# Gate products of v placed by a new rule in the attention steps, and four constant products more

**Trace summary.** One profiled execution on the slowest core, in us unless ns is written; L12 is line 12 of the kernel. 1 busy time (PEld: TensorE's weight loads), 2 busy tenths in 40 slices (PEclk: granted clock), 3 DMA queues, 4 the chain that ended last, 5 costly groups with the idle time before them and its releaser, 6 DMA issues.

```text
span 620.5 us, 11332 instructions
## 1 busy us (share of the span) xinstructions
PE 580.2 (94%) x3873; PEld 533.9 (86%) x3874; DVE 421.7 (68%) x1124; ACT 318.6 (51%) x782; POOL 341.0 (55%) x416
## 2 busy tenths in 40 slices
PE   8999999993349999999999999999999999999996
PEld 5888888882229999999999999999999999999984
DVE  4769888978835776768985566747746646656663
ACT  4678778752305766767775444433534424424410
POOL 5122211210012502268886999997997898687623
PEclk9999999995559999999999999999999999999999
DMA  9994261415022776667663222313222323210102
GB/s 189 264 198 104 53 181 33 157 34 161 1 54 69 242 235 218 206 220 253 207 216 96 80 83 69 102 44 93 69 69 68 119 87 100 69 49 21 35 1 101
DMA packets 87667, 72.13 MB, mean 116 GB/s; under 512 B 39992, under 2 KB 74808, under 8 KB 87608
## 3 DMA queue, kind: packets, MB, share of 16 engines
q1 hardware_dynamic: 83360, 64.63, 35.6%
q0 software_dynamic: 1920, 6.29, 3.0%
q10 hardware_dynamic: 2328, 0.46, 0.4%
HBM read 65.08 MB, written 6.29 MB: 115 GB/s over the span
## 4 chain that ended last, share of the span: by engine, by line
PE 82%; DVE 8%; POOL 4%; ACT 2%; issue 2%; DMA 1%; DVEq 0%; SPq 0%; ACTq 0%; POOLq 0%
PE psum L1919 12%; PE psum L1998 9%; PE psum L2001 9%; PE psum L2000 9%; PE psum L1734 6%; PE psum L1920 5%; PE psum L1913 5%; PE psum L1914 5%; PE psum L1912 5%; PE psum L1692 4%; PE psum L1713 3%; PE psum L1669 2%; DVE above L1382 2%; PE psum L1758 1%; DVE w_lo L1126 1%
## 5 line engine op out<-in xcount | busy, mean ns | idle before, releaser
L794 POOL TENSOR_TENSOR w_lo<-w_raw,w_hi 128x512 fp32r<-128x512 f32 x96 | 109.6, 1174 | 24.1 <-ACT w_hi L1019 24.1
L1919 PE MATMUL psum<-h_hl,w_hi 128*128 128x384 f32 x256 | 75.4, 363 | 0.9 <-POOL w_lo L717 0.5
L1919 PE MATMUL psum<-x_hl,w_hi 128*128 128x384 f32 x256 | 73.5, 359 | 0.3 <-DVE x_hl L1517 0.3
L2000 PE MATMUL psum<-x_hl,w_hi 128*128 128x384 f32 x216 | 72.2, 334 | 0.0
L877 ACT ACTIVATE w_hi<-w_raw 128x1024 fp32r<-128x1024 f32 (+1 forms) x72 | 69.1, 960 | 0.1
L1126 DVE TENSOR_TENSOR w_lo<-w_raw,w_hi 128x1024 fp32r<-128x1024 f32 x44 | 65.1, 1479 | 0.0
L1645 DVE TENSOR_TENSOR o_acc<-psum,o_acc 128x512 f32<-128x512 f32 x60 | 41.2, 690 | 34.2 <-PE psum L1914 34.0
L1920 PE MATMUL psum<-h_hl,w_lo 128*128 128x192 f32 x256 | 64.1, 250 | 0.0
L1920 PE MATMUL psum<-x_hl,w_lo 128*128 128x192 f32 x256 | 64.1, 250 | 0.0
L1998 PE MATMUL psum<-x_hl,w_hi 128*128 128x384 f32 x168 | 56.3, 335 | 0.4 <-POOL w_lo L794 0.4
L1998 PE MATMUL psum<-t_first,w_hi 128*128 128x384 f32 x168 | 56.3, 335 | 0.0
(11 more groups left out here) (232 smaller groups left out, 1552.0 us busy)
## 6 DMA issues: line engine op xcount, KB each, us to landing
w_raw<-in_moe_w_dram SPq DMA_DIRECT2D x32, 1024.0 KB, 5.1
w_raw<-in_moe_w_a_dram SPq DMA_DIRECT2D x12, 512.0 KB, 3.7
w_raw<-in_moe_w_b_dram SPq DMA_DIRECT2D x12, 512.0 KB, 3.5
w_raw<-in_moe_w_out_dram SPq DMA_DIRECT2D x12, 512.0 KB
k_raw<-in_k_dram SPq DMA_DIRECT2D x16, 192.0 KB, 4.4
v_sb<-in_v_dram SPq DMA_DIRECT2D x16, 192.0 KB, 4.0
xs_scratch<-x_rows SPq DMA_DIRECT2D x8, 384.0 KB, 3.4
q_raw<-in_q_dram SPq DMA_DIRECT2D x14, 192.0 KB, 4.4
```

The source lines that it names most:

```text
L794: return nc.gpsimd.tensor_tensor(out_t, t, hi_t.bitcast(f32), ALU.subtract)
L1919: nc.tensor.matmul(bk[:, 0:2 * CAP], lhs_hi, rhs_both, start=first, stop=False)
L2000: nc.tensor.matmul(o, w_h, t_lo[:, t, :], start=False, stop=False, skip_group_check=True)
```

**Old kernel.**

- time, median of 3 runs: 621.74 us (620.62 to 623.20)
- the profiled execution: 622.22 us, span 620.5 us
- TensorE busy: 580.2 us, 94% of the span
- VectorE busy: 421.7 us, 68%
- ScalarE busy: 318.6 us, 51%
- GpSimd busy: 341.0 us, 55%
- chain that ended last, by engine: PE 82%, DVE 8%, POOL 4%, ACT 2%, issue 2%, DMA 1%
- granted TensorE clock, mean: 0.96 of full speed

**Task.**

```python
def reference(...):                       # cut to what matters
    keep = is_sink | in_window            # q, k, v: (2, 8, 768, 64)
    scores = np.where(keep, scale * q @ k.T, -1e9)
    a = exp(scores - max) / (sum + 1e-9)
    x = (a @ v), as rows of (1536, 512)
    logits = x @ w_gate                   # w_gate (512, 8)
    # tokens are given to experts by the sorted logits, 192 to each
    out[mask_e] = relu(x[mask_e] @ w1[e]) @ w2[e]
    return ((out @ w_a) * (out @ w_b)) @ w_out
```

**Modification.** The rule for the gate products of v is new. Before, `GATES_AT` listed them by hand: all seven products of pair 0 ahead of the first step, and those of the other pairs between 7 and 1 steps ahead of their pair's first step (bunched in steps 4 and 5 for pair 1). VectorE copied them in two batches for each pair, the first of three blocks and the sinks (four copies), the second of three blocks (two copies). Now `gates_at(t)` gives one block in each step, two steps ahead of the step in which that block is the own one, and the sinks' product beside block 0. Each product is copied by itself, with two copies of 8 columns for each head's side, so the copies go from 48 to 112 over the kernel while the products stay 56. Ahead of the first step stand three products instead of seven. The turning of v for a pair moves to the turns two ahead of and one behind the start of that same pair, so pair 7's two jobs now lie in turns 40 and 43, where there was none. GpSimd's wait for the sinks' gate sums follows. The start gets two constant products (128x512 bf16, results unused) more ahead of the first transposes, and two behind the first gate products.

```diff
@@ -330,12 +330,8 @@
                 elif g + 1 < PAIRS:
                     jobs += [(t - 1, 0, "k", g + 1, 0), (t, 0, "k", g + 1, 1),
                              (t + 2, 0, "q", g + 1, 0), (t + 3, 0, "q", g + 1, 1)]
-                if g == 0:
-                    jobs += [(t + 4, 0, "v", 1, 0), (t + 4, 1, "v", 1, 1)]
-                elif g == 1:
-                    jobs += [(t + 1, 0, "v", 2, 0), (t + 2, 1, "v", 2, 1)]
-                elif g + 1 < PAIRS:
-                    jobs += [(t - 2, 0, "v", g + 1, 0), (t + 1, 0, "v", g + 1, 1)]
+                if g > 0:
+                    jobs += [(t - 2, 0, "v", g, 0), (t + 1, 0, "v", g, 1)]
             return sorted(jobs)
 
         SIDES = len(side_list())
@@ -367,25 +363,24 @@
 
         SINKS_AT = {NBLK * g + NBLK - 1: g + 1 for g in range(PAIRS - 1)}
 
-        GATES_AT = {4: [(1, 0), (1, 1), (1, 2)], 5: [(1, NBLK), (1, 3), (1, 4), (1, 5)],
-                    7: [(2, 0), (2, 1)], 8: [(2, 2), (2, NBLK)], 9: [(2, 3)], 10: [(2, 4)], 11: [(2, 5)]}
-        for g in range(3, PAIRS):
-            for no, piece in enumerate((0, 1, 2, NBLK, 3, 4, 5)):
-                GATES_AT.setdefault(NBLK * g - 7 + no, []).append((g, piece))
-        GATES_KEPT = {}
-        for t, products in GATES_AT.items():
-            for g, piece in products:
-                if piece in (NBLK, NBLK - 1):
-                    GATES_KEPT.setdefault(t, []).append((g, 0 if piece == NBLK else 1))
-
-        def value_gates(pr, half):
-
-            return [v_sb[:, pr, 3 * half:3 * half + 3, at:at + E] for at in (0, PW - E)]
-
-        def sink_gates(g):
+        def gates_at(t):
+
+            g, i = divmod(t + 2, NBLK)
+            if g == PAIRS:
+                return []
+            return [(g, i)] + ([(g, NBLK)] if i == 0 else [])
+
+
+        def gates_home(g, piece):
 
             b, pr = divmod(g, NPAIR)
-            return [sink_raw[:, b, pr, at:at + E] for at in (0, PW - E)]
+            tile = sink_raw[:, b, pr, :] if piece == NBLK else v_sb[:, pr, piece, :]
+            return [tile[:, at:at + E] for at in (0, PW - E)]
+
+        def gates_sum(piece):
+
+            at = 2 * PW + 2 * E * piece
+            return bank[6][0:SINK_ROWS if piece == NBLK else P, at:at + 2 * E]
 
         SINK_STEPS = [t for t in range(STEPS_A) if t % NBLK > 0]
 
@@ -683,7 +678,7 @@
                     pool.wait_ge(sink_in, 16 * 6)
                     pool.wait_ge(first_gates_kept, 1)
                 else:
-                    pool.wait_ge(x_kept, next(t for t in GATES_KEPT if (g, 0) in GATES_KEPT[t]) + 1)
+                    pool.wait_ge(x_kept, NBLK * g - 1)
                 nc.gpsimd.tensor_copy(v_sink[:, b, pr, :], sink_raw[:, b, pr, :]).then_inc(sink_rounded, 1)
                 pool.wait_ge(sink_rounded, g + 1)
                 at = (last_rows, b, pr)
@@ -1187,23 +1182,17 @@
                 i, pr = n % NBLK, n // NBLK
                 dve.wait_ge(rden_ready, t + 1)
                 dve.wait_ge(o_ready, t + 1)
-                for g, half in GATES_KEPT.get(t, []):
-                    keep_gates(g, half)
+                for g, piece in gates_at(t):
+                    keep_gates(g, piece)
                 o = bank[6][:, t % 2 * PW:(t % 2 + 1) * PW].rearrange("p (h d) -> p h d", h=2)
                 nc.vector.tensor_tensor(x_rows[:, b * NBLK + i, pr, :].rearrange("p (h d) -> p h d", h=2),
                                         o, rden[:, t % 4, :].unsqueeze(2).to_broadcast([P, 2, PW // 2]),
                                         ALU.mult).then_inc(x_kept, 1)
 
-            def keep_gates(g, half):
-
-                at = 2 * PW + 8 * E * half
-                blocks = bank[6][:, at:at + 6 * E].rearrange("p (i n) -> p i n", n=2 * E)
-                sinks = bank[6][0:SINK_ROWS, at + 6 * E:at + 8 * E]
-                for z, kept in enumerate(value_gates(g % NPAIR, half)):
-                    op = nc.vector.tensor_copy(kept, blocks[:, :, z * E:(z + 1) * E])
-                if half == 0:
-                    for z, kept in enumerate(sink_gates(g)):
-                        op = nc.vector.tensor_copy(kept, sinks[:, z * E:(z + 1) * E])
+            def keep_gates(g, piece):
+
+                for z, kept in enumerate(gates_home(g, piece)):
+                    op = nc.vector.tensor_copy(kept, gates_sum(piece)[:, z * E:(z + 1) * E])
                 return op
 
             def sum_logits(first, last):
@@ -1238,8 +1227,8 @@
             invert_den(1)
             dve.wait_ge(sink_in, 16 * 6)
             dve.wait_ge(first_gates, 1)
-            for half in range(2):
-                op = keep_gates(0, half)
+            for piece in (0, 1, NBLK):
+                op = keep_gates(0, piece)
             op.then_inc(first_gates_kept, 1)
             for t in range(1, STEPS_A + 1):
                 if t < STEPS_A:
@@ -1724,9 +1713,10 @@
 
                 pe.wait_ge(x_kept, t)
                 o = bank[6][:, t % 2 * PW:(t % 2 + 1) * PW]
-                for g, block in GATES_AT.get(t, []):
-                    pe.wait_ge(side_done, side_number("v", g, block % NBLK // 3) + 1)
-                    gate(g % NPAIR, block)
+                for g, piece in gates_at(t):
+                    if g > 0:
+                        pe.wait_ge(side_done, side_number("v", g, piece % NBLK // 3) + 1)
+                    gate(g % NPAIR, piece)
                 t0 = 1 if i == 0 else 0
                 for h in range(2):
                     for blk in range(t0, 2):
@@ -1748,15 +1738,11 @@
                     op = nc.tensor.transpose(bk[:, jj * P:(jj + 1) * P], v_sb[:, pr, 3 * half + jj, E:PW - E], ident[:])
                 return op
 
-            def gate(pr, block):
-
-                if block == NBLK:
-                    at = 2 * PW + 6 * E
-                    return nc.tensor.matmul(bank[6][0:SINK_ROWS, at:at + 2 * E], sinkT[:], wg[:, pr, :], start=True,
-                                            stop=True, skip_group_check=True)
-                at = 2 * PW + 8 * E * (block // 3) + 2 * E * (block % 3)
-                return nc.tensor.matmul(bank[6][:, at:at + 2 * E], vT[:, block * P:(block + 1) * P], wg[:, pr, :],
-                                        start=True, stop=True, skip_group_check=True)
+            def gate(pr, piece):
+
+                turned = sinkT[:] if piece == NBLK else vT[:, piece * P:(piece + 1) * P]
+                return nc.tensor.matmul(gates_sum(piece), turned, wg[:, pr, :], start=True, stop=True,
+                                        skip_group_check=True)
 
             def side_jobs(t, late):
                 for job, (at_t, at_late, kind, g, half) in enumerate(side_list()):
@@ -1778,7 +1764,7 @@
                         op = transposed(bank[7], (q_raw, k_raw)[kind == "k"], pr, half)
                     op.then_inc(side_ready, 1)
             pe.wait_ge(spin_ready, 1)
-            spinning(12, bank[0])
+            spinning(14, bank[0])
             pe.wait_ge(consts, 4)
             for half in range(2):
                 if half == 0:
@@ -1800,9 +1786,10 @@
             scores(2)
             pe.wait_ge(wg_in, 32)
             pe.wait_ge(first_vT, 2)
-            for block in range(NBLK + 1):
-                op = gate(0, block)
+            for piece in (0, 1, NBLK):
+                op = gate(0, piece)
             op.then_inc(first_gates, 1)
+            spinning(2, bank[7])
             for t in range(1, STEPS_A + 1):
                 if t < STEPS_A:
                     transposes(t)
```

**Effect.** Change in run time: -0.36%.

| | before | after |
|---|---|---|
| time, median of 15 runs each | 622.04 us (620.21 to 625.75) | 620.31 us (619.35 to 621.59) |
| span of the profiled execution | 620.5 us | 618.6 us |
| VectorE busy | 421.7 us | 425.3 us |
| start of the last `x_kept` product (step 47) | 140.57 us | 138.74 us |

The ratio after to before is 0.9964, with a 95% interval of 0.9946 to 0.9982: a small gain, under 0.5% by its middle. The ratios in this document are not quotients of the two medians, which differ here by 1.73 us (0.9972, inside the interval). In the two profiled executions the whole gain is made in the attention: the last step is kept 1.83 us earlier and the span is 1.9 us shorter.

A forecast was written before the change was run, and what follows sets the result against it. The prediction took TensorE to bound the attention, with something to spare at both ends. Gains of 1 us from moved v work and 0.5 us from the clock, less 0.5 us for copies, gave 620.7 us, range 617.8 to 623.2.

The forecast's parts named there:

- the time would fall by about 1 us: Whole kernel: the sum is 1 us down, to 620.7 us; within 0.5% had chance 0.74, faster by over 0.5% 0.17.
- the gain of the moved work: Attention's two ends: about 2 us of one pair's v work moves to pair 7's turns, half for free, gaining 1 us.
- clock term: First steps: clock at 0.50 for about 3 us costs about 1.5 us; fewer narrow and two wide products ahead gain 0.5 us.
- TensorE sets the pace in the middle of the attention: Attention, 46 to 68 us: TensorE is busy 22.00 of 22 us, while VectorE has 1.6 us left.
- the 64 more copies: VectorE ahead of x_kept: copies go from 6.2 to 12.8 us, idle time takes most, 0.5 us of loss.
- The strongest way to the other side: Weight-splitting stretches: late x_kept makes TensorE wait 0.15 us in most of 48 steps, 625 us; slower by over 0.5%: 0.09.

**Why the prediction was right, and where its reasons were not.**

**The main cause.** The changed kernel took 620.31 us against 622.04 us in the median, ratio 0.9964 (0.9946 to 0.9982). In the two profiled executions the last attention step was kept 1.83 us earlier. The largest part that belongs to the change is a wait of TensorE for GpSimd that went away: 0.9 us. In the kernel before, pair 1's sink gates were kept only in step 5, GpSimd waited for them in its own program order, and the sinks of step 7 came late to TensorE, which stood still from 34.81 to 35.68 us. With nothing changed in the kernel before but this one product, moved a step earlier, the wait was gone, the steps from 8 on came 0.92 us earlier than the start of that execution accounts for, and the median was 620.96 us against 621.76 us for the kernel before on the same chip (ratio 0.9991, 0.9982 to 1.0000): the trace shows the gain, the time only leans the same way. With the late wait put back into the changed kernel, 0.43 us came back. By the Trainium skill, page "TensorE: Matmul & The Clock Gate", section "Architectural detail", ScalarE and VectorE take their queues strictly in order, and GpSimd does so on each of its cores; by that rule a wait for one thing holds up all that stands behind it. The trace agrees: the split of step 7, whose probabilities were there at 29.77 us, ran at 34.95 us, right behind the two operations on the sink values.

The rest of the 1.83 us: 0.85 us is a fall of the granted clock to 0.50 in the profiled execution of the kernel before, which a kernel with the same first instructions did not have. Everything else that the change moves or adds comes by this sum to less than 0.1 us net. Between the kernel before with the sink product moved (last step at 139.13 us) and the changed kernel (138.74 us) lie 0.39 us, but 0.32 us of that is only an earlier start in that execution: at 12 us, ahead of the first gate products, the changed kernel was already so far ahead (12.16 against 12.48 us). How the 1.73 us between the medians divides is not shown. On two other chips the kernel before had a median of 621.76 and 621.56 us, so a part of the 1.73 us may lie in the executions drawn.

**That the time would fall by about 1 us: right, in part by luck.** It said 620.7 us, counted down from 621.74 us, and the time is 620.31 us, down from 622.04 us: a fall of 1.73 us, inside the range. The sum came out well with its largest term, GpSimd's wait, missing, the gain of the moved work eaten by the copies, and a clock term whose reason is not shown.

**That TensorE sets the pace in the middle of the attention: right.** From step 11 to step 36 the changed kernel stays 3.7 us ahead, with 0.4 us to and fro, while VectorE's busy time over the whole span rose from 421.7 to 425.3 us.

**That one pair's v work, about 2 us, would leave the early turns and that half of it would be free at the end, 1 us in all: the size is too large, the place was wrong.** The prediction priced only the seven gate products and left out the six transposes; with pair 7's v work done twice, the whole of it cost 2.14 us. Against the kernel before with the sink product moved, the changed kernel gains 2.2 us by step 11, of which 0.3 us is the earlier start, and gives back 1.85 us by step 47. With the start taken off that is 0.07 us net, and with the gate sums copied in batches, where 0.2 us of 0.89 us is the start (139.13 to 138.24 us), 0.7 us net. Pair 7's turns have no room: the work cost 1.85 us there when it was moved in, and 2.14 us more when it was done twice. What is left over comes from the early turns. By turn 11 they have lost two jobs of three transposes (0.38 us each, by TensorE's timeline) and five gate products (0.15 us each), 1.5 us by this count, and gained 1.9 us. Where the other 0.4 us went before was not tested; the bunches of three and four products and of six copies in steps 4 and 5 stood there. The prediction took the lower rate of matmuls in the last window (8.6 in a microsecond against 9.1) for room, while the same row had TensorE busy for 16.78 of 17 us. Its turns have other shapes in them, and a rate of instructions over mixed shapes is no measure of idle time. In the early window (22 to 46 us) TensorE was busy 23.04 of 24 us, and 0.87 us of what it lacked was the one wait for GpSimd, which the prediction did not ask after.

**That the clock's fall costs 1.5 us and that the constant products would shorten it and give 0.5 us: the cost was too high, the gain is not shown.** The kernel before with the sink product moved has the same first steps and no constant product more, and its clock stayed at 1.00 too; set against it the fall cost 0.85 us, and at the full clock TensorE waits 0.63 us for GpSimd in that stretch, so part of the slower work filled idle time. The fall was a thing of the profiled execution. The kernel before with the four constant products alone kept the clock in its profile and took 621.45 us, ratio 0.9997 (0.9985 to 1.0009): no gain in the median. What can be said is how often the mean clock was low: the kernel before had a mean clock of 0.960 or less in 15 of 56 executions, which took 622.74 us in the median against 621.43 us for the others; kernels with the four constant products had it in none of 61, and two kernels without them in 1 of 22 (one more, of 712 us, not counted). So they may keep away the slower executions, up to 625.75 us, which the changed kernel's spread (619.35 to 621.59) no longer has; whether it is they or the rest of the changes stays open.

**That the 64 more copies would cost 0.5 us, ahead of `x_kept` in the stretch in which VectorE also splits weights: size about right in the trace, place wrong.** The copies' own busy time between 20 and 150 us went from 5.4 to 12.1 us. With the sums copied three blocks at a time the last step came 0.50 us earlier, or 0.62 us with a later start taken off, of which 0.27 us was there in the mean of steps 9 to 41 and the rest arose in pair 7's last steps. There that kernel also has its last product one step earlier, so the copies' own share is 0.6 us at most. The medians (620.17 and 620.31 us) don't show it.

**The strongest way to the other side** (`x_kept` late in each step, 625 us) did not come: TensorE waited for `x_kept` 0.9 us in all in the changed kernel, 0.5 us before.

**What to carry to other kernels.**

When work is spread anew over the steps of a pipeline, look first for an engine that waits out of turn: a slow, idle engine with one wait for a distant result holds up all that stands behind it in its program, and the busiest engine pays. Work that is moved within a stretch that one engine bounds is paid where it lands; test that by doing it twice there before counting on room. A term that rests on the clock in one profile needs the clocks of many executions beside it. And before two traces are set against each other step by step, the difference of their starts has to be taken off: here it was up to 0.9 us, as much as the effect looked for.

**What the runs showed of the hardware.**

The same start of the program ran with the clock at 0.50 for some 3 us in one execution and at 1.00 in another, which cost 0.85 us by 18 us. Executions of the kernel before with a mean clock of 0.960 or less took 1.3 us longer in the median than the others (622.74 and 621.43 us). The same nine constant products of 512 columns at the start took 2.95 us in one execution and 3.86 us in another, and the first transposes behind them began at 6.43 and 7.34 us. With twelve constant products instead of fourteen they began at 6.39 us in one execution and at 6.71 us in another, so the two more cost no time at the start that stands out from this spread.
